# Eight expert groups and a feed-forward layer behind attention: new order of the first phase, and token tiles of one batch

## The diff under test

The first phase gets three places a step in place of two. A batch's attention stages stand at new places of their own on each of TensorE, ScalarE and VectorE, and batches start 15 places (5 steps) apart, where before it was 12 half steps (6 steps). Some loads and stages at the start change places. Behind the first phase, the tiles of the expert groups are the batches: a batch's hidden slice is two pieces of 288 tokens, in three banks in turn, and the 64 tokens that are left of an even batch are joined to the next batch, which so has five blocks. The weight products of a batch's tile stand in front of its first three down slices, in two banks, and the four weight rows of the next group are split in one batch. The last group turns 8 blocks for the feed-forward layer (before: 12), whose first tiles turn 4, 3 and 3 (before: 2 each). The six tiles of 384 tokens stay in the first phase.

```diff
-FIRST_STAGE = {1: -2, 2: 10, 3: 22}
-STAGES_OF_BATCH = 12
-WRITTEN_OUT = 3
+
+FIRST_SLOT = {1: -2, 2: 13, 3: 28}
...
+EARLY_TURNS = 2 * WIDE_BLOCKS
+FFN_TURNS = (WIDE_BLOCKS, REST_BLOCKS, REST_BLOCKS)
...
+PIECE = SEQ // 2
+MAIN_BLOCKS = SEQ // P
+TAIL = SEQ - MAIN_BLOCKS * P
+PAIR_BLOCKS = 2 * SEQ // P
+BATCH_UPS = 2 * SLICES
+GROUP_UPS = BATCH * BATCH_UPS
+H_BANKS = 3
+
+PRODUCT_SLICE = (0, 1, 1, 2)
...
+def slots_at(slot, written_out):
+    return [(b, slot - first) for b, first in FIRST_SLOT.items()
+            if slot - first >= (written_out if b == 1 else 0)]
...
+def part_columns(batch, piece):
+
+    if batch % 2 == 0:
+        return [(piece * PIECE, 0, PIECE)]
+    if piece == 0:
+        return [(MAIN_BLOCKS * P + TAIL, 0, TAIL), (0, TAIL, PIECE - TAIL)]
+    return [(PIECE - TAIL, 0, PIECE)]
+
+
+def batch_blocks(batch):
+
+    main = [(j, j * P) for j in range(MAIN_BLOCKS)]
+    return main if batch % 2 == 0 else [(MAIN_BLOCKS, MAIN_BLOCKS * P)] + main
...
+        def h_bank(n):
+            return H_BANK + n % H_BANKS
...
+        def weight_products(group, batch):
+
+
+            if batch == 0:
+                return group, 1
+            if batch == 2 and not (isinstance(group, int) and group + 1 == MOE_GROUPS):
+                return group + 1, 0
+            return None
+
+        def product_bank(pair):
+            return WP_LATER_BANK if pair % 2 == 0 else h_bank(BATCH_UPS - H_BANKS)
+
+        def early_turns(group, batch):
+
+
+            if isinstance(group, int) and group + 1 == MOE_GROUPS and batch >= 2:
+                return range(PAIRS * (batch - 2), PAIRS * (batch - 1))
+            return range(0)
...
+            load_q(0)
             for row in range(2):
                 sp.dma_start(raw_rows[:, row], weights[0, row]).then_inc(raw_loaded[row], 16)
-            load_q(0)
+            load_k(1)
             for row in range(2, SLICES):
                 sp.dma_start(raw_rows[:, row], weights[0, row]).then_inc(raw_loaded[row], 16)
-            load_k(1)
...
-            def attention_stage(b, i):
-                if i in (0, 1):
-                    scores1(b, i)
-                if i == 2:
+            def attention_slot(b, i):
+                if i == 0:
+                    scores1(b, 0)
+                if i == 3:
+                    scores1(b, 1)
+                if i == 4:
                     turn_a1(b)
-                if i == 3:
+                if i == 5:
                     packed(b)
-                if i == 4:
+                if i == 6:
                     turn_packed(b)
-                if i == 5:
+                if i == 8:
                     scores2(b, 0)
-                if i in (7, 9):
-                    scores2(b, (i - 5) // 2)
-                if i == 6:
                     first_product(b)
+                if i == 10:
+                    scores2(b, 1)
+                if i == 14:
+                    scores2(b, 2)
+
+            def attention(slot):
+                for b, i in slots_at(slot, 5):
+                    attention_slot(b, i)
...
+            scores1(1, 0)
+            keep_busy(6)
             first_product(0)
-            scores1(1, 0)
-            pe.wait_ge(a2T_ready, 1)
-            keep_busy(6)
             scores1(1, 1)
             pe.wait_ge(a2T_ready, 2)
-            keep_busy(4)
+            keep_busy(6)
             turn_a1(1)
...
+            def up_part(b, f, first, width, dest):
+                tokens = slice(first, first + width)
+                for g in range(KEY_TILES):
+                    w_hi, w_lo = wp_hi[b][:, g, f * P:(f + 1) * P], wp_lo[b][:, g, f * P:(f + 1) * P]
+                    nc.tensor.matmul(dest, w_hi, a2_hi[b][:, g, tokens], start=(g == 0), stop=False)
+                    nc.tensor.matmul(dest, w_hi, a2_lo[b][:, g, tokens], start=False, stop=False)
+                    mm = nc.tensor.matmul(dest, w_lo, a2_hi[b][:, g, tokens], start=False,
+                                          stop=(g == KEY_TILES - 1))
+                return mm
...
             for step in range(GROUP_STEPS):
                 tile, f = step // SLICES, step % SLICES
+                attention(3 * step)
                 if f == 0:
                     pe.wait_ge(a2_split, 2 * tile + 2)
                     pe.wait_ge(wp_split, KEY_TILES * (pieces(tile)[-1][0] + 1))
                 if step >= 2:
                     pe.wait_ge(h_split, step - 1)
                 up(tile, f, bank[:, FIRST_H_BANK + step % 2, 0:TILE])
-                for b, i in stages_at(2 * step):
-                    attention_stage(b, i)
+                attention(3 * step + 1)
                 if step >= DOWN_LAG:
                     first_down(step - DOWN_LAG)
-                for b, i in stages_at(2 * step + 1):
-                    attention_stage(b, i)
+                attention(3 * step + 2)
...
-            def expert_tile(group, par, tile):
-                step, blocks = steps_before(group, tile), blocks_before(group, tile)
-                if tile % 3 == 0:
-                    pe.wait_ge(wp_split, FIRST_PRODUCTS + 2 * (product_index(group, tile // 3, PAIRS - 1) + 1))
-                if tile == 0:
+            def expert_tile(group, par, b):
+                ups, blocks = ups_before(group, b), blocks_before(group, b)
+                products, turns = weight_products(group, b), early_turns(group, b)
+                if b % 2 == 0:
+                    pe.wait_ge(wp_split, FIRST_PRODUCTS + 2 * (product_index(group, b // 2, PAIRS - 1) + 1))
+                if b == 0:
                     pe.wait_ge(row_split, (group + 1) * SLICES)
+                for n in range(BATCH_UPS):
+                    if n >= H_BANKS:
+                        pe.wait_ge(h_split, ups + n - H_BANKS + 1)
+                    elif n == 2 and b % 2 == 1 and weight_products(group, b - 1):
+                        of_group, s = weight_products(group, b - 1)
+                        pe.wait_ge(wp_split, FIRST_PRODUCTS + 2 * (product_index(of_group, s, PAIRS - 1) + 1))
+                    f, piece = n // 2, n % 2
+                    up_part(b, f, piece * PIECE, PIECE, bank[:, h_bank(n), 0:PIECE]).then_inc(up_done, 1)
+                pe.wait_ge(block_added, blocks)
                 for f in range(SLICES):
-                    pe.wait_ge(h_split, step - SLICES + f + 1)
-                    up(tile, f, bank[:, H_BANK + f, 0:TILE])
-                for f in range(SLICES):
-                    for at_slice, of_group, s, pair in weight_products(group, tile):
-                        if at_slice == f:
-                            pe.wait_ge(wp_split, FIRST_PRODUCTS + 2 * product_index(of_group, s, pair))
+                    for pair in range(PAIRS):
+                        if products and PRODUCT_SLICE[pair] == f:
+                            of_group, s = products
+                            if pair == 1:
+                                pe.wait_ge(h_split, ups + BATCH_UPS - 2)
+                            pe.wait_ge(wp_split, FIRST_PRODUCTS + 2 * product_index(of_group, s, pair) - 2)
                             pe.wait_ge(row_split, of_group * SLICES + pair + 1)
-                            weight_product(s, pair, bank[:, WP_LATER_BANK, :])
-                    turns = early_turns(group, tile)
-                    if f < len(turns):
-                        pe.wait_ge(block_added, blocks_before(MOE_GROUPS - 1, 0) + turns[f] + 1)
+                            weight_product(s, pair, bank[:, product_bank(pair), :])
+                    if turns:
+                        if b == 3:
+                            pe.wait_ge(h_split, ups + BATCH_UPS - 2)
                         turn_block(turns[f])
-                    pe.wait_ge(h_split, step + f + 1)
-                    for j in range(BLOCKS):
-                        if f == 0:
-                            pe.wait_ge(block_added, blocks - BLOCKS + j + 1)
-                        down(par, f, j)
+                    pe.wait_ge(h_split, ups + 2 * f + 2)
+                    if b % 2 == 1 and f == 0:
+                        if weight_products(group, b - 1):
+                            of_group, s = weight_products(group, b - 1)
+                            pe.wait_ge(wp_split, FIRST_PRODUCTS + 2 * (product_index(of_group, s, PAIRS - 1) + 1))
+                        else:
+                            pe.wait_ge(m_split, PAIRS)
+                    for at_bank, column in batch_blocks(b):
+                        down(par, f, at_bank, part_hi[f][:, column:column + P], part_lo[f][:, column:column + P])
...
+            def attention_slot(b, i):
                 if i == 2:
+                    exp1(b, 0)
+                if i == 3:
+                    exp1(b, 1)
                     copy_a1T(b)
-                if i in (5, 7, 9):
-                    exp2(b, (i - 5) // 2)
-                if i == 6:
+                if i == 7:
                     first_high(b)
-                if i in (6, 8, 10):
-                    a2_high(b, (i - 6) // 2)
```

(237 more changed lines are left out.)

52 lines of the change are left out of this document (25 added, 27 removed).

## The computation

```python
# q, k, v: 4 batches x 8 heads x 576 tokens x 64; p: 4 x 8 x 32 x 64
p_packed = sm_attn(p, k, v)            # softmax(p k^T / 8) v
out = sm_attn(q, p_packed, p_packed)   # -> x: 2304 tokens x 512
p = domain_probs / (domain_probs.sum(-1, keepdims=True) + 1e-09)
for e in range(4):                     # w1: 4 x 512 x 1024, w2: 4 x 1024 x 512
    h = np.maximum(x @ w1[e], 0.0)
    out += p[:, e:e + 1] * (h @ w2[e])
h = x @ w_in                           # 512 x 2048, w_out 2048 x 512
return (h - np.tanh(h)) @ w_out
```

## Baseline

| what | value |
|---|---|
| time, median of 3 runs | 1146.35 us (1141.55 to 1148.31) |
| the profiled execution: time, span | 1146.39 us, 1144.6 us |
| TensorE (PE) busy | 1120.6 us, 98% |
| VectorE (DVE) busy | 707.7 us, 62% |
| ScalarE (ACT) busy | 420.2 us, 37% |
| chain that ended last: PE, DVE, DMA, ACT | 92%, 4%, 2%, 1% |
| high part of a hidden slice, 128x384, ACT (line 804) | 192 times, 491 ns |
| low part of it, DVE (line 1085) | 192 times, 557 ns |
| wait of TensorE for the second load of k (line 423) | once, 1.7 us |
| weighted sum of a block, DVE (line 1130) | 126 times, 751 ns |

### One profiled run, no edit

One profiled execution on the slowest core, in us unless ns is written; L12 is line 12 of the kernel. 1 busy time (PEld: TensorE's weight loads), 2 busy tenths in 40 slices (PEclk: granted clock), 3 DMA queues, 4 the chain that ended last, 5 costly groups with the idle time before them and its releaser, 6 DMA issues.

```text
span 1144.6 us, 14609 instructions
## 1 busy us (share of the span) xinstructions
PE 1120.6 (98%) x5773; PEld 960.3 (84%) x5773; DVE 707.7 (62%) x1227; ACT 420.2 (37%) x795; POOL 3.4 (0%) x9
## 2 busy tenths in 40 slices
PE   7988899999999999999999999999999999999998
PEld 5666688888888888888888888888888888888887
DVE  6845855455455555545454555478877786877666
ACT  3222243233232333323332333245454444545343
POOL 1000000000000000000000000000000000000000
PEclk9988899999999999999999999999999999999999
DMA  9321010101101101101101001000100100000011
GB/s 363 130 84 42 17 57 19 38 19 32 42 2 38 37 1 37 38 2 38 37 1 56 19 19 38 19 19 19 35 3 19 37 19 19 18 1 1 37 74 56
DMA packets 11905, 45.25 MB, mean 40 GB/s; under 512 B 1344, under 2 KB 1344, under 8 KB 10432
## 3 DMA queue, kind: packets, MB, share of 16 engines
q1 hardware_dynamic: 11840, 44.34, 11.1%
HBM read 39.62 MB, written 4.72 MB: 39 GB/s over the span
## 4 chain that ended last, share of the span: by engine, by line
PE 92%; DVE 4%; DMA 2%; ACT 1%; issue 1%; SPq 0%
PE bank L565 11%; PE bank L567 11%; PE bank L566 11%; PE bank L555 6%; PE bank L557 6%; PE bank L556 6%; PE bank L666 6%; PE bank L659 6%; PE bank L658 6%; PE bank L657 6%; PE bank L668 6%; PE bank L667 6%; DMA kT<-k_t 2%; PE bank L492 1%; PE bank L493 1%; PE bank L494 1%
## 5 line engine op out<-in xcount | busy, mean ns | idle before, releaser
L565 PE MATMUL bank<-down_hi,part_hi 128*128 128x512 f32 x576 | 227.8, 395 | 4.3 <-DVE acc L1095 4.3
L566 PE MATMUL bank<-down_lo,part_hi 128*128 128x512 f32 x576 | 225.8, 392 | 0.0
L567 PE MATMUL bank<-down_hi,part_lo 128*128 128x512 f32 x576 | 225.8, 392 | 0.0
L804 ACT ACTIVATE part_hi<-bank 128x384 fp32r<-128x384 f32 x192 | 94.2, 491 | 322.2 <-PE bank L557 322.1
L1085 DVE SCALAR_TENSOR_TENSOR part_lo<-bank,part_hi 128x384 fp32r<-128x384 f32 x192 | 107.0, 557 | 129.5 <-ACT part_hi L804 129.4
L555 PE MATMUL bank<-a_hi,wp_hi 128*128 128x384 f32 (+1 forms) x512 | 158.7, 310 | 1.1 <-DVE a_lo L996 1.0
L557 PE MATMUL bank<-a_hi,wp_lo 128*128 128x384 f32 (+1 forms) x512 | 157.5, 308 | 0.0
L556 PE MATMUL bank<-a_lo,wp_hi 128*128 128x384 f32 (+1 forms) x512 | 157.2, 307 | 0.0
L1001 DVE TENSOR_TENSOR wp_lo<-bank,wp_hi 64x512 fp32r<-64x512 f32 x112 | 77.2, 689 | 99.3 <-ACT wp_hi L764 97.5
L565 PEld LDWEIGHTS bank<-down_hi,part_hi 128*128 128x128 f32 x576 | 108.9, 189 | 29.8 <-issue 5.1
L567 PEld LDWEIGHTS bank<-down_hi,part_lo 128*128 128x128 f32 x576 | 108.8, 189 | 23.2
(11 more groups left out here) (100 smaller groups left out, 1448.3 us busy)
## 6 DMA issues: line engine op xcount, KB each, us to landing
stage<-weights SPq DMA_DIRECT2D x44, 512.0 KB, 3.4
qT<-q_t SPq DMA_DIRECT2D x4, 1152.0 KB, 8.3
vS<-v_s SPq DMA_DIRECT2D x4, 1024.0 KB, 6.3
kT<-k_t SPq DMA_DIRECT2D x3, 1152.0 KB, 7.6
out<-acc SPq DMA_DIRECT2D x3, 1024.0 KB, 4.3
raw_rows<-weights SPq DMA_DIRECT2D x4, 512.0 KB, 10.7
out<-acc SPq DMA_DIRECT2D x6, 256.0 KB, 2.1
kT<-k_t SPq DMA_DIRECT2D x2, 576.0 KB, 4.7
```

The lines of the kernel that those rows point to most:

```text
L565: nc.tensor.matmul(to, s_hi, w_hi, start=(f == 0), stop=False)
L566: nc.tensor.matmul(to, s_hi, w_lo, start=False, stop=False)
L567: mm = nc.tensor.matmul(to, s_lo, w_hi, start=False, stop=(f == SLICES - 1))
```

## On the chip

Run time went down by 3.4%.

The kernel after takes 1107.3 us (median of 4 runs, 1106.98 to 1108.12), the kernel before in the same comparison 1146.8 us (1141.55 to 1148.31). The ratio is 0.9662 with a 95% interval of 0.9635 to 0.9689: 39.5 us, or 3.4%, faster. Against 13 later runs of the kernel before, whose median is 1143.5 us, it is 36.2 us.

The account below looks back on a forecast made before the run. The prediction took TensorE to bound the kernel nearly everywhere. From 1146 us it took 9 us for the expert groups (12 less 3 for new waits) and 12 us for the first phase (11 plus 1), giving 1125 us, range 1108 to 1140.

Parts of the forecast that it names:

- TensorE is never idle in the expert groups, so only cheaper matmuls can help: Seven expert groups: making all 288 wide cuts a group's up half from 27.4 to 25.7 us, 12 us in all.
- 3 us back for new waits in the groups: Expert groups: 3 us deducted, as the fourth piece waits for VectorE's sums and four weight rows precede one batch's sums.
- Most of the wait for the first exponential goes: First phase: a whole step between the first scores' halves removes most of TensorE's 9.2 us wait.
- The first phase gives 11 us: First phase: most of the first exponential's wait and part of the clock's loss go, 11 us together.
- An earlier load of k, 1 us: Load of k: loading it earlier takes about 1 us off its wait of 1.7 us.
- The way to the slower side: Expert groups: VectorE and ScalarE reach sums late, 2 to 3 us stall a group; about 1154 us; chance of slower 0.06.

## Review

### Why the prediction came out as it did

The main cause is the first phase: 23.4 of the 38.9 us between the two spans were gained before its last sums (164.62 us before, 141.22 us after), and a kernel with the new tiles but the old first phase took 1130.6 us against 1107.3 us. TensorE idled at the ends of three batches of the attention, for 3.9, 4.0 and 2.9 us, and ran for a time at the half rate of 1.2 GHz behind them. Two of the three waits came from VectorE's queue: the last third of one batch's second softmax stood ahead of the row maximum that the next batch needs, and the maximum started 4.3 us after its scores were done (59.06 against 54.78 us). Moving that third behind the maximum in the kernel before, with no matmul moved, took each of these waits from 4.0 to 0.7 us and the time from 1143.5 to 1133.9 us. Its last sums start at 152.81 us, and so this one move gives 11.8 of the 23.4 us by the traces, clock included. In the changed kernel the maximum starts at 49.65 us, 0.2 us after scores that end at 49.41, and the stretch from 50 to 150 us has 0.24 us of idle time and full clock.

The second cause is the tiles, 15.5 us: the seven expert groups took 579.0 us before and 562.0 us after, and 561.8 us with the new tiles behind the old first phase; 1.5 of these 17.0 us are work that moved into the feed-forward layer.

The forecast's sum had 12 us for the first phase and 9 us for the groups; the traces have 23.4 and 15.5. Both terms were too small, the first one by about half.

Point by point:

- **"TensorE is never idle in the expert groups, so only cheaper matmuls can help": right.** The pace by starts was 174 ns for 384 columns and 111 ns for 192; the change makes both 288 wide. Forecast 134 ns and 25.7 us of up half a group (before 27.4), measured 132.5 ns and 25.4 us. The seven groups gained 15.5 us, without four block turns that only moved; forecast 12.
- **"3 us back for new waits in the groups": wrong.** No wait appeared. VectorE's sums end in time for the fourth piece, and the four weight rows fit behind the pieces of their batch.
- **"Most of the wait for the first exponential goes": right in size, wrong in its cause.** 9.2 us became 1.8 us. The forecast put it down to the step that now lies between the two halves of the first scores, and that step failed: with the halves set close again in the changed kernel the time was 1107.4 us and no wait came back, and at the seam of batches 1 and 2 the greater distance is only 1.35 us of work. The new order on VectorE ends the wait without it. That this part of the forecast came true was luck. The row said who ended the wait (ScalarE's exponential); why that one was late stood one link further back, in VectorE's timeline.
- **"The first phase gives 11 us": the term that was too small, 23.4 us measured.** Two parts were left out. The wait for the sums (4.3 us) was counted as staying; it went. Of the clock's 10 us only a part was counted, and all of it came back, since it hung on the waits: with 32 matmuls that compute nothing put into each of two waits of the kernel before, which then ended no sooner, the clock stayed at 1.00 behind them and the time fell by 3.4 us. The 10 us are those of the profiled execution; a usual run of the kernel before lost about 5.7 us (mean clock 0.995).
- **"An earlier load of k, 1 us": right in kind, small.** That wait went from 1.7 to 1.1 us.
- **The way to the slower side**, VectorE and ScalarE late at the sums through 40 smaller pieces a group, did not come about: the two are busy 65% and 39% of the span, before 62% and 37%.

The Trainium skill, "TensorE: Matmul & The Clock Gate", section "LDWEIGHTS (loading the stationary operand)", gives the time of a weight load in ns as about its columns divided by 1.2; for 128 columns that is 107 ns, an estimate by this rule. If the loads follow one another, a matmul with a load of its own then comes no faster than that however narrow it is; the pace of 111 ns of the 192 wide ones agrees. The trace's own records of these loads last 192 ns each, but start every 111 ns, so one load's record is not its price.

The Trainium skill, "TensorE: Matmul & The Clock Gate", section "What's actually happening", says that the clock gate has a half and a full rate and follows how busy TensorE has lately been; the granted clock of 0.50 from 100 to 105 us, behind the second seam, and the 1.00 there with the wait filled, agree.

Not settled: which of the other new places removed the third wait, the one of 2.9 us for the sums, and gave the rest of the first phase's gain, 152.81 - 141.22 = 11.6 us. Moving the last third alone left 2.0 us of wait for the sums and 3.2 us at the turning of the exponentials. A greater distance between the halves with the old order on VectorE was not run.

### What to carry to other kernels

Where stages of one chain follow each other over several engines that work in order, look at the seam: the tail of one round and the head of the next share a queue, and the head should stand first where the busiest engine waits for it; the row of the wait names the last link, and the queue of the engine behind that link names the cause. Price a wait of TensorE with the clock that it takes along: in this kernel the waits at the seams cost 10.8 us by themselves and up to 10.3 us in clock (5.7 us in a usual run). And make tiles equally wide where the narrow ones meet a floor: two matmuls of 192 columns took 222 ns here, one of 384 took 174 ns.

### What the runs showed of the hardware that was not expected

- **A floor under narrow matmuls.** By starts, with a load of 128 columns for each, 111 ns for 192 columns, 132.5 for 288, 174 for 384, 227 for 512. The 32 matmuls of 128 columns that were put into a wait took 3.68 us, (3.68 - 0.27) / 31 = 110 ns each, with 0.27 us for a last one as for the 192 wide ones: no less than those of 192.
- **The same wait does not always cost clock.** In the profiled execution of the kernel before, three waits of 2.9 to 4.0 us were each followed by some 3.4 us of loss. With the old first phase under the new tiles the same three waits cost clock twice (0.50 and 0.83 from 60 to 70 us, 0.66 from 100 to 105), and the third, of 2.9 us, nothing: 1.00 from 130 to 145 us. With the first two waits filled the third, again 2.9 us, cost nothing either. A shorter wait can cost it too: with the last third moved, TensorE waited 2.1 us for a load of q, with only transposes in the 1.8 us ahead of the wait, and the clock was 0.50 from 20 to 22 us. What decides it is not shown. That the cost comes and goes fits the spread of the times: 1141.4 to 1148.3 us for the kernel before, 1107.0 to 1108.1 us for the one without such waits.
